# Gate and skip scores of the first eight token tiles: VectorE row products in place of TensorE

**Profiler page.** How to read it: one execution, slowest core, us unless ns; L and a number is a source line. 1 busy time by engine, 2 the same in 40 slices (tenths; PEclk the granted TensorE clock), 3 DMA queues, 4 the chain that set the end, 5 groups by cost and what they waited for, 6 DMA issues and landing times.

```text
span 660.4 us, 9309 instructions
## 1 busy us (share of the span) xinstructions
PE 643.4 (97%) x3550; PEld 577.9 (88%) x3550; DVE 352.8 (53%) x478; ACT 320.0 (48%) x463; POOL 245.1 (37%) x201
## 2 busy tenths in 40 slices
PE   7899999999999999999999999999999998999996
PEld 7699999999999998888888888888888788999995
DVE  5888778787888752446432222223234335666551
ACT  3477777777777776544434223343233321433330
POOL 5145587777777789036040000000000238121111
PEclk9999999999999999999999999999999978999998
DMA  6753666766654404323003000006455339999000
GB/s 146 183 127 86 148 150 148 160 165 159 159 132 109 108 6 150 105 80 95 1 1 127 1 1 0 1 21 234 159 174 182 124 132 339 398 361 336 23 12 25
DMA packets 68350, 83.68 MB, mean 127 GB/s; under 512 B 34262, under 2 KB 44502, under 8 KB 68306
## 3 DMA queue, kind: packets, MB, share of 16 engines
q1 hardware_dynamic: 65298, 78.65, 40.0%
q0 software_dynamic: 1280, 3.65, 1.6%
q10 hardware_dynamic: 1728, 0.79, 0.5%
HBM read 56.64 MB, written 8.44 MB: 99 GB/s over the span
## 4 chain that ended last, share of the span: by engine, by line
PE 94%; DVE 2%; DMA 1%; ACT 1%; issue 1%; POOL 0%; POOLq 0%; DVEq 0%; ACTq 0%
PE banks L1317 20%; PE banks L1325 20%; PE banks L1468 9%; PE banks L1489 7%; PE banks L1277 5%; PE banks L1278 5%; PE banks L1279 5%; PE banks L1244 5%; PE banks L1261 5%; PE banks L1262 5%; PE banks L1225 2%; PE banks L1357 2%; PE banks L1232 1%; DVE row_max L899 1%; PE banks L1347 1%
## 5 line engine op out<-in xcount | busy, mean ns | idle before, releaser
L1064 DVE SCALAR_TENSOR_TENSOR g<-exp_min_h,banks 128x512 f32<-128x512 f32 x48 | 33.0, 687 | 180.4 <-ACT exp_min_h L804 180.4
L550 POOL TENSOR_TENSOR probs_lo<-probs,probs_hi 128x768 fp32r<-128x768 f32 x64 | 108.0, 1705 | 53.0 <-ACT probs_hi L720 52.7
L1317 PE MATMUL banks<-x_hi,w_split 128*128 128x512 f32 x384 | 126.1, 389 | 0.0
L1325 PE MATMUL banks<-w_split,g_hi 128*128 128x512 f32 x384 | 119.8, 393 | 0.0
L801 ACT ACTIVATE exp_min_h<-banks 128x512 f32<-128x512 f32 x48 | 28.7, 598 | 168.6 <-PE banks L1317 168.6
L899 DVE TENSOR_REDUCE row_max<-banks 128x1 f32<-128x768 f32 x96 | 88.9, 954 | 28.8 <-PE banks L1244 28.7
L712 ACT ACTIVATE probs<-banks 128x768 f32<-128x768 f32 x96 | 77.6, 808 | 55.0 <-PE banks L1262 54.8
L1317 PEld LDWEIGHTS banks<-x_hi,w_split 128*128 128x128 f32 x384 | 72.1, 188 | 14.9
L1325 PEld LDWEIGHTS banks<-w_split,g_hi 128*128 128x128 f32 x384 | 71.0, 188 | 14.5 <-DVE g_lo L963 0.5
L720 ACT ACTIVATE probs_hi<-probs 128x768 fp32r<-128x768 f32 x96 | 80.7, 842 | 0.0
L1325 PE MATMUL banks<-w_split,g_lo 128*128 128x512 f32 x192 | 74.8, 390 | 0.0
(11 more groups left out here) (172 smaller groups left out, 1086.7 us busy)
## 6 DMA issues: line engine op xcount, KB each, us to landing
expert_w<-in_moe_w SPq DMA_DIRECT2D x32, 1024.0 KB, 7.3
w_raw<-in_moe_w_in SPq DMA_DIRECT2D x16, 256.0 KB, 4.4
w_raw<-in_moe_w_out SPq DMA_DIRECT2D x16, 256.0 KB, 4.8
qk_nat<-in_q SPq DMA_DIRECT2D x16, 192.0 KB, 4.3
v_nat<-in_v SPq DMA_DIRECT2D x16, 192.0 KB, 4.4
q_lo_hi_T<-qk_hi_T SPq DMA_DIRECT2D x16, 192.0 KB, 3.7
q_lo_hi_T<-qk_lo_T SPq DMA_DIRECT2D x16, 192.0 KB, 4.2
rden_rows<-den_rows SPq DMA_DIRECT2D x8, 384.0 KB
```

The source lines that it names most:

```text
L550: pool.tensor_tensor(p_lo[:, n % RING, :, 0:HALF], probs[:, n % RING, :].rearrange("p (b n) -> p b n", b=2), p_hi[:, n % RING, :, 0:HALF]. ...
L1317: mm = pe.matmul(banks[:, g % 2, 0:BN], w, x, start=(c == 0 and i == 0), stop=(c == KC - 1 and i == 2))
L1325: mm = pe.matmul(banks[:, 2 + t, :], g, W[:, j, part, :], start=(j == 0 and i == 0), stop=(j == FT - 1 and i == 2))
```

**Timings so far.**

| what | value |
| --- | --- |
| median of 3 timed runs | 662.24 us (661.42 to 664.02) |
| span of the profiled execution | 660.4 us |
| PE busy | 643.4 us (97%) |
| DVE busy | 352.8 us (53%) |
| ACT busy | 320.0 us (48%) |
| PE's share of the chain that ended last | 94% |
| granted TensorE clock, slices of 335 to 389 us and 447 to 519 us | 1.00 |

**Reference program.**

```python
# x: 1536 x 512, after the attention
h = x @ w_in                                    # 512 -> 2048
g = np.where(h > 0.0, h, np.exp(np.minimum(h, 0.0)) - 1.0)
x = g @ w_out                                   # 2048 -> 512
skip_score = x @ w_skip                         # w_skip: 512
do_compute = skip_score > 0
xc = x[do_compute]
logits = xc @ w_gate                            # w_gate: 512 x 8
e_idx = np.argmax(logits, axis=1)
...                                             # gate_w: softmax of the logits at e_idx
for e in range(8):
    mask = e_idx == e
    h = np.maximum(xc[mask] @ w1[e], 0.0)
    y[mask] = gate_w[mask, None] * (h @ w2[e])
out[do_compute] = xc + y
```

**Patch.** For token tiles 0 to 7 TensorE no longer transposes y and no longer multiplies by the gate columns. The host lays out a 9 x 512 array `gate_rows` (eight gate columns and the skip vector as rows). SyncE broadcasts each row to 128 partitions by DMA when block 0's last `up` is done. VectorE then computes each score as a `tensor_tensor_reduce` of a y tile (128x512) with a row, product to PSUM bank 6 or 7 and sum to `logits`: 36 instructions per block, three per step in the steps 4 to 15 of block 1 and five per step from step 2 on in block 2. To make room in SBUF the buffer of the exponentials is given up: ScalarE writes min and exp into the buffer `g` itself, and waits for the low part of two steps before. ScalarE's copies of the next block's y wait until the scores of this one are done. GpSimd's second half of the split of block 2's x waits for the first four scores. The routing of the eight tiles moves one step later. The scores of the last four tiles stay on TensorE.

```diff
+    inputs["gate_rows"] = np.concatenate([inputs["moe2_w_gate"].T, inputs["moe2_w_skip"][None, :]])
...
-        e_neg = sb("exp_min_h", [P, 2, BN], F32)[0]
         gb = sb("g", [P, 2, BN], F32)[0]
+        row67, row67_at, _ = sb("gate_rows_67", [P, 2, DM], F32)
...
+            def load_row8(n):
+                sp.dma_start(gate_row(n, EXPERTS), gate_rows[EXPERTS:EXPERTS + 1, :].broadcast_to([P, DM]))\
+                    .then_inc(s_["row8_loaded"], 16)
             for n in range(BLOCKS - 1):
+                sp.wait_ge(s_["h_done"], FT * (n + 1))
+                load_row8(n + 1)
+                if n == 0:
+                    for e in range(EXPERTS):
+                        row = gate_row(1, e)
+                        sp.dma_start(row, gate_rows[e:e + 1, :].broadcast_to([P, DM])).then_inc(s_["rows_loaded"], 16)
                 store_y(n, out, "y_stored")
...
                 split_x(n, slice(0, 2))
+                pool.wait_ge(s_["gated"], BT)
                 split_x(n, slice(2, 4))
...
             def y_copies(n):
                 if n:
+                    act.wait_ge(s_["gated"], n * BT * GATE_ROWS)
...
-                    reached(act, "g_ready", g - 1)
-                    act.activation(e_neg[:, g % 2, :], banks[:, g % 2, 0:BN], ACT.Relu, scale=-1.0)\
+                    reached(act, "gl_ready", g - 1)
+                    act.activation(gb[:, g % 2, :], banks[:, g % 2, 0:BN], ACT.Relu, scale=-1.0)\
...
+            def row_scores(n, first, stop):
+                for x in range(max(first, 0), min(stop, BT * GATE_ROWS)):
+                    e, t = EXPERTS - x // BT, x % BT
+                    i = BT * (n - 1) + t
+                    if x < BT:
+                        dve.wait_ge(s_["row8_loaded"], 16 * n)
+                        dve.wait_ge(s_["y_ready"], i + 1)
+                    elif x == BT and n == 1:
+                        dve.wait_ge(s_["rows_loaded"], 16 * EXPERTS)
+                    done = BT * GATE_ROWS * (n - 1) + x
+                    reached(dve, "gated", done - 1)
+                    dve.tensor_tensor_reduce(out=banks[:, 6 + done % 2, :], in0=y_sb[:, t, :], in1=gate_row(n, e), scale=1.0,
+                                             scalar=0.0, op0=ALU.mult, op1=ALU.add,
+                                             accum_out=logits[:, i, e:e + 1]).then_inc(s_["gated"], 1)
...
-                    if n and 3 <= j < 3 + BT:
-                        y_T_copy(BT * (n - 1) + j - 3)
-                    elif n and j == 3 + BT:
-                        logits_copy(n - 1)
+                    if n == 1:
+                        row_scores(n, 3 * (j - 4), 3 * (j - 3))
+                    elif last:
+                        row_scores(n, 5 * (j - 2), 5 * (j - 1))
...
-                    if n and 3 <= j < 3 + BT:
-                        y_transposes(BT * (n - 1) + j - 3)
-                    if n and 4 <= j < 4 + BT:
-                        scores_of(BT * (n - 1) + j - 4)
-                    if last and j == 10:
+                    if last and j == 11:
                         ranks(0)
-                    elif last and j == 13:
+                    elif last and j == 14:
                         slots(0, 0)
-                    elif last and j == 14:
+                    elif last and j == 15:
                         pe.wait_ge(s_["told_gates"], 1)
                         slots(0, 1)
```

More of the change, by code:

```diff
@@ L36 @@
 EARLY_T = TILES - BT
+GATE_ROWS = EXPERTS + 1
 MASKED = float(2 ** 30)
@@ L84, with build @@
 PSUM_AT = {x: n for n, x in enumerate(PSUM_ORDER)}
-def build(nc, q, k, v, proj, w_in, w_out, w_skip, w_gate, w1, w2, out, y_rows):
+def build(nc, q, k, v, proj, w_in, w_out, w_skip, w_gate, gate_rows, w1, w2, out, y_rows):
     ctx = ExitStack()
@@ L172, in build @@
         y_sb = sb("y", [P, BT, DM], F32)[0]
-        y_T, y_T_at, ff_end = sb("y_T", [P, 2, KC, P], F32)
+        row45, y_T_at, ff_end = sb("gate_rows_45", [P, 2, DM], F32)
+        row03 = [sb(f"gate_row_{e}", [P, DM], F32, at=XT_at + e * TOKENS * 4)[0] for e in range(4)]
+        row8 = [sb(f"gate_row_8_{n}", [P, DM], F32, at=xh_at + (n * KC + 3) * BN * 4)[0] for n in range(2)]
         y_T_last = sb("y_T_last", [P, BT, KC, P], F32, at=free_at)[0]
@@ L229, in build @@
         names = []
-        names += "const_loaded gates_loaded const_step const_ready rows_ready proj_step proj_high proj_ready table_in consts2 row_step".split()
+        names += "const_loaded gates_loaded rows_loaded row8_loaded gated const_step const_ready rows_ready proj_step proj_high proj_ready table_in consts2 row_step".split()
         names += "first_rows tq_done hi_done lo_done pj_done bits_done m_done max_done mx_ready mt_done neg_done".split()
@@ L295, in low_ready, with gate_row @@
             return s_["p_lo_pool"], len(others) * h + others.index(t) + 1
+        def gate_row(n, e):
+            if e == EXPERTS:
+                return row8[n - 1][:, :]
+            return row03[e][:, :] if e < 4 else row45[:, e - 4] if e < 6 else row67[:, e - 6]
         lg_flat = logits[:, :, :].rearrange("p t e -> p (t e)")
@@ L799, in _ @@
                     act.wait_ge(s_["h_done"], g + 1)
-                    reached(act, "g_ready", g - 1)
-                    act.activation(e_neg[:, g % 2, :], banks[:, g % 2, 0:BN], ACT.Relu, scale=-1.0)\
+                    reached(act, "gl_ready", g - 1)
+                    act.activation(gb[:, g % 2, :], banks[:, g % 2, 0:BN], ACT.Relu, scale=-1.0)\
                         .then_inc(s_["e_step"], 1)
                     act.wait_ge(s_["e_step"], g + 1)
-                    act.activation(e_neg[:, g % 2, :], e_neg[:, g % 2, :], ACT.Exp, scale=-1.0).then_inc(s_["e_ready"], 1)
+                    act.activation(gb[:, g % 2, :], gb[:, g % 2, :], ACT.Exp, scale=-1.0).then_inc(s_["e_ready"], 1)
                     if g:
@@ L812, in _ @@
                         high_of_w(j + 2)
-                    if n == BLOCKS - 1 and j == 11:
+                    if n == BLOCKS - 1 and j == 12:
                         exponentials(0)
@@ L971, in y_T_copy, with logits_copy @@
             def y_T_copy(i):
[L973 to L984, removed]
+                t = i - EARLY_T
+                dve.wait_ge(s_["yT_done"], t + 1)
+                dve.tensor_copy(y_T_last[:, t].rearrange("p c n -> p (c n)"), banks[:, t, :]).then_inc(s_["yT_ready"], 1)
+            def logits_copy():
+                dve.wait_ge(s_["lg_step"], BT)
+                n9 = BT * GATE_ROWS
+                dve.tensor_copy(lg_flat[:, EARLY_T * GATE_ROWS:], banks[:, 7, 0:n9]).then_inc(s_["lg_read"], 1)
+            def row_scores(n, first, stop):
[12 more added lines that the diff above has]
+                                             accum_out=logits[:, i, e:e + 1]).then_inc(s_["gated"], 1)
             count = [0]
@@ L1020, in choose @@
                 lg, best = logits[:, t, 0:EXPERTS], pick_e[:, t, 0:EXPERTS]
-                dve.wait_ge(s_["lg_read"], BLOCKS - 1 + i)
+                if i:
+                    dve.wait_ge(s_["lg_read"], 1)
+                else:
+                    dve.wait_ge(s_["gated"], EARLY_T * GATE_ROWS)
                 dve.tensor_reduce(top[:, t], lg, AX.X, ALU.max).then_inc(s_["best_known"], 1)
@@ L1062, in _ @@
                     dve.wait_ge(s_["e_ready"], g + 1)
-                    reached(dve, "gl_ready", g - 1)
-                    dve.scalar_tensor_tensor(gb[:, g % 2, :], e_neg[:, g % 2, :], -1.0, banks[:, g % 2, 0:BN],
+                    dve.scalar_tensor_tensor(gb[:, g % 2, :], gb[:, g % 2, :], -1.0, banks[:, g % 2, 0:BN],
                                              ALU.add, ALU.max).then_inc(s_["g_ready"], 1)
@@ L1073, in _ @@
                         inverse_den(PAIRS - 1)
-                    if n and 3 <= j < 3 + BT:
-                        y_T_copy(BT * (n - 1) + j - 3)
-                    elif n and j == 3 + BT:
-                        logits_copy(n - 1)
+                    if n == 1:
+                        row_scores(n, 3 * (j - 4), 3 * (j - 3))
+                    elif last:
+                        row_scores(n, 5 * (j - 2), 5 * (j - 1))
                     if n == 1 and j == 9:
                         token_rows()
-                    if last and j == 9:
+                    if last and j == 10:
                         choose(0)
-                    elif last and j == 11:
+                    elif last and j == 12:
                         places(0)
-                    elif last and j == 12:
+                    elif last and j == 13:
                         gates(0)
@@ L1088, in _ @@
                 y_T_copy(i)
-            logits_copy(BLOCKS - 1)
+            logits_copy()
             choose(1)
@@ L1340, in y_transposes @@
                 pe.wait_ge(s_["y_ready"], i + 1)
[L1341 to L1345, removed]
+                to = banks[:, i - EARLY_T, :]
                 for c in range(KC):
@@ L1350, in scores_of @@
             def scores_of(i):
[L1351 to L1355, removed]
```

(7 more changed lines are left out.)

**Effect.** New time over old: 0.983, so faster.

The changed kernel takes 651.23 us (median of 4, 650.5 to 652.13). The kernel before took 663.13 us in its 4 runs, and 662.32 us over the 19 runs that went beside the experiments. The ratio estimated from the runs is 0.983, with a 95% interval of 0.9812 to 0.9848: 1.7% faster (the two medians of the table alone give 0.982).

What follows compares the result with a forecast made beforehand. The prediction took TensorE, busy without a gap in the dense layer, to set the pace. From 662.2 us it took 11.0 us for the removed scores, plus little: 651.5 us, between 649.5 and 656.5.

Steps and rivals of the forecast that it cites:

- The size, 11.0 us: TensorE in the dense layer: removed scores of four tiles cost 5.5 us, two blocks 11.0 us, all on the path.
- VectorE keeps pace: VectorE in the dense layer: five products at 0.7 us plus 1.2 us ELU work make 4.7 of 5.44 us.
- The way to the other side, products at half the rate: VectorE products at 1.4 us: five plus ELU take 8.2 us a step, giving 664 us; chance of slower 0.05.
- 6 us of slack: Some 6 us absorb part of VectorE's 19 us lag if products run at half rate, leaving 13 us of TensorE waiting.
- The rest costs nothing: Gate rows have some twenty microseconds to land, the buffer shared with `g` frees a step early, routing moves with its consumers.
- up to 1 us for lost slack: At step ends: an allowance of up to 1 us for slack lost through the change.

**Why the prediction was right.**

The main cause of the 1.7%: TensorE sets the pace of the dense layer without a gap, and the transposes and narrow products of the scores took 5.5 us of its stream in each of two blocks. With TensorE's old instructions put back, and the scores still computed on VectorE, the six steps around them went from 32.64 to 38.16 us (38.17 before the change), and the kernel took 662.83 us against 662.32 of the kernel before: all of the gain was gone.

- *The size, 11.0 us, read from the chain and not from busy time.* Right: the prediction took 5.5 us for each block from six steps of the chain, and these steps fell from 38.17 to 32.64 us in both blocks. The timed medians differ by 11.9 us, or 11.1 us with the larger sample of the old kernel. The forecast was 651.5 us, the measurement 651.23. TensorE's busy times for this work (eight narrow passes 0.96 us, four transposes 0.60 us) overlap their neighbours. Start to start they took 0.79 and 0.44 us, and the matmul group behind lost 0.05 to 0.16 us more. Put back alone, the transposes cost 0.48 us a tile and the narrow products 0.96 us.
- *A narrow product is dear.* The prediction took that from the chain without saying why. A pass of 9 columns came every 0.10 us, less than half of what a pass of 512 columns takes (0.23 us) for a 57th of the columns, and hardly less than a transpose of 128 columns (0.11 us). The Trainium skill, "TensorE: Matmul & The Clock Gate", section "LDWEIGHTS (loading the stationary operand)", gives the time of a weight load as the columns of the weights divided by 1.2, in nanoseconds; an estimate from it for 128 columns is 107 ns. The trace comes near it: eight passes in 0.79 us are 99 ns each. That it is the weight load which sets this pace is not shown.
- *VectorE keeps pace.* Right: 0.7 us a product was assumed, and one starts every 0.65 us, with the read of its sum overlapped. Five of them and 1.21 us of ELU work make 4.5 us of the 5.44 us step, and 0.89 us of it stayed idle.
- *The way to the other side, products at half the rate.* The prediction priced it at 664 us: VectorE 2.8 us too long in each of seven steps, 19 us in all, of which 6 us of slack are absorbed. The half rate did not come, but the mechanism is real: with every product done twice, ten in a step, the kernel took 664.28 us, 13.05 us more than the changed kernel, and TensorE waited for VectorE's low part. That the two numbers agree is luck in part, since two terms were off and made up for each other. The slack was put at 6 us, going by the `up` two steps on (its 8.2 us count from the end of the one `up` to the start of the other); but the low part binds first: in the changed kernel it is done at 443.29 us and the `down` that takes it starts at 446.10, 2.8 us later. The excess was put at 2.8 us a step, where 7.65 - 5.44 = 2.2 us were measured. So 19 - 6 and 7 x 2.2 - 2.8 come to about the same 13 us, and at the last wait TensorE was 12.6 us late. The lower clock behind that wait cost another 1.9 us, and later stages gave 1.3 us back.
- *A rule by which the half rate would come.* The prediction gave no reason for the half rate. The products here read two f32 operands from SBUF and give a sum. The Trainium skill, "Vector Engine (DVE) Microarchitecture Reference", section "Points that are easy to get wrong", says that an instruction of its `S2S2D2_STT` layout with two non-bf16 SBUF sources runs at half throughput. The trace does not show the layout of these products; if they fall under that rule, the measurement contradicts it. A product starts 0.65 us after the one before, while behind an ELU instruction of the same size, with one operand in PSUM, and behind the low part, with two f32 operands in SBUF and no sum, the next one starts after 0.60 to 0.61 us.
- *The rest costs nothing.* The prediction let the gate rows land in time, the buffer shared by ScalarE and `g` come free early and the routing move along, and allowed up to 1 us for lost slack. Right, and the 1 us was not needed: the last gate row for block 1 was issued at 342 us, each of the last four took at most 7.5 us to land, and the first of these was used at 373 us. No wait of TensorE shows in the dense layer, and six steps take exactly six times 5.44 us.
- *The profiled spans differ by 10.4 us, less than the medians.* At the last step of block 2 the changed kernel is 11.7 us ahead (its `down` group there begins at 512.44 us, before at 524.2): 11.06 us from the two blocks, and 0.53 us that its run was already ahead when block 1's six steps began. That lead dates from the start of the run (the first projection matmul starts at 9.15 us, before at 9.78), so the scores did not give it. Behind that its profiled run loses 1.3 us, 1.05 of them in the first expert, whose 64 matmuls took 9.81 us and before 8.76. The granted clock tells why. In the kernel before it was 0.59 from 548 to 552 us, the matmuls having begun at 548.4, and 1.00 from 552 on; after, with the matmuls from 537.1 on, it was 0.50 from 536 to 540 us and 0.73 from 540 to 544. With all of TensorE's old work put back it rose as late as after the change (0.50 from 548 to 552 us, with the matmuls from 548.3 on, and 0.71 in the 4 us behind), so the change is not shown to be the cause.

**What to carry to other kernels.**

Where one engine sets the pace without a gap, price its small instructions by what they take from start to start in the chain, and not by their columns or their modelled busy time. Here eight passes of 9 columns took 0.79 us and were more than half of the gain. Moving such work to an engine with idle time paid in full, because it fitted into the step of the engine that sets the pace, with 0.89 us to spare. Twice the work no longer fitted, cost 13 us and undid the whole gain. The slack that counts is that of the hand-over which binds first, here the low part's 2.8 us and not the ELU's 6.

**What was not expected of the hardware.**

With each product done twice, TensorE waited six times in block 2, once a step of 7.65 us: five waits of 1.65 to 1.92 us and one of 0.29. The waits were not the whole loss. Behind the second and the last the granted clock fell to 0.50, and a `down` of 2.72 us took 4.44 and 4.61 us; behind the other four it stood at 1.00, after waits of 1.91 and 1.92 us too. Nothing here tells which wait is followed by a fall.

At the start of the experts, where TensorE comes out of waits for routing and gather, the moment at which 2.4 GHz returns differs between the profiled runs. The first expert's 64 matmuls took from 8.76 to 10.27 us over the six profiled kernels, so this alone is worth about 1 us of a run's time.

VectorE's instructions with two f32 operands in SBUF lasted longer when they started while GpSimd split x. In the changed kernel GpSimd's second half of that split now falls among the products: it ran from 373.32 us on, and the product at 373.74 took 1.53 us where its neighbours took 0.69 to 0.73. With the products doubled, three products beside the split took 1.53, 1.78 and 1.77 us. The low part at 339.24, beside the first half of the split, took 1.14 us and mostly 0.68 to 0.69 elsewhere; the ELU instruction at 376.71, with one operand in PSUM, kept its 0.69 us beside the split. The cause was not tried by itself. It cost nothing here, since that step of block 1 has three products and was left with 1.39 us of idle time; what it does to a step of five products, with 0.89 us to spare, was not run.
